# A three-layer kernel: work moved in the first half, the attention loop, the last Fourier batch and the first MLP block

## The diff under test

- First half: `up(2)` and `up(3)` go ahead of the transposes of q, ScalarE's copies of them one tile later; the transposes of k's maxima go ahead of `up(4)`, their spreading behind `down(2)`; one weight chunk is cast ahead of `xk_hi`.
- Loop and batch 0: in the second half of a batch ScalarE takes the relu of tile 7 ahead of one scaling and of `xr_hi`, VectorE divides its mixing accordingly; q's maxima go ahead of k's.
- Fourier stage: the load of `un` for block 0 is issued in batch 2, not batch 6; its statistics and root move to batches 3, 5 and 6; the four turns of block 0 are spread over the last token tiles, with other PSUM banks.
- First MLP block: the sixteen `add_form` of GpSimd were done four at each of the tiles 2 to 5; now each is done one tile ahead of the cast of its sum, and the sums are made at tiles 5 to 13 (before, 3 to 12).

```diff
@@ -390,7 +390,7 @@
     def sums_at_step(f):
-        per = (0, 0, 0, 1, 1, 2, 1, 2, 2, 1, 2, 2, 2)
+        per = (0, 0, 0, 0, 0, 1, 1, 2, 2, 2, 2, 2, 2, 2)
         return range(sum(per[:f]), sum(per[:f + 1])) if f < len(per) else range(0)
@@ -469,7 +469,7 @@
     def turn_bank(m, j):
-        return bank[(6, 7, 2, 3)[j] if m == 0 else 6 + j % 2]
+        return bank[(6, 7, 6, 2)[j] if m == 0 else 6 + j % 2]
 
@@ -752,13 +752,13 @@
                 store_u(b, q)
-                if q == 0 and b == B - 2:
-                    all_stored(sp, 2)
-                    load_un(0)
                 if b == 0 and q in (1, 2, 3, 4):
...
                     load_w1(A12, q - 1)
+                if b == 2 and q == 5:
+                    all_stored(sp, 1)
+                    load_un(0)
                 if b == 1 and q == 5:
@@ -975,20 +975,18 @@
             up(0)
-            if begin:
-                q_turn(0, range(3, 5))
-            elif beside and h == 0:
+            if beside and h == 0 and not begin:
                 k_max_turn(b + 1)
             up(1)
-            if begin:
-                q_turn(0, range(5, 6))
             for f in range(NF):
+                if begin and f == 2:
+                    k_max_turn(1)
                 if f + 2 < NF:
                     up(f + 2)
+                if begin and f < 2:
+                    q_turn(0, (range(3, 5), range(5, 6))[f])
                 if beside and h == 0:
-                    if begin and f == 2:
-                        k_max_turn(1)
-                    if f == (3 if begin else 0):
+                    if not begin and f == 0:
                         k_max_spread(b + 1)
@@ -1000,6 +998,8 @@
                 down(f)
+                if begin and f == 2:
+                    k_max_spread(1)
                 if begin and f in (4, 5):
@@ -1032,9 +1032,14 @@
                 if m == 0:
-                    pe.wait_ge(*((u_added, NT * (B - 1) + (j + 3)) if j < 2 else (ds_ready, NT * B - 1)))
+                    if j < 2:
+                        pe.wait_ge(u_added, NT * (B - 1) + (j + 3))
+                    elif j == 2:
+                        turned_away(pe, 0, 0)
+                    else:
+                        pe.wait_ge(ds_ready, NT * B - 1)
                 elif m == 1 and j < 2:
-                    turned_away(pe, 0, j)
+                    turned_away(pe, 0, 2 - j)
                 elif j < 2:
@@ -1099,8 +1104,10 @@
             for q in range(NT):
+                if last and q == NT - 2:
+                    turn(0, range(1))
                 if last and q == NT - 1:
-                    turn(0, range(1))
+                    turn(0, range(1, 3))
                 tokens(q)
@@ -1108,7 +1115,7 @@
             if last:
-                turn(0, range(1, NJ))
+                turn(0, range(3, NJ))
 
@@ -1148,8 +1155,8 @@
                         pe.wait_ge(ds_ready, NT * B)
-                        if j in (2, 3):
-                            turned_away(pe, 0, j)
+                        if j == 2:
+                            turned_away(pe, 0, 3)
                     mm = split3(bank[j][:], h[:, 0, j * P:(j + 1) * P], h[:, 1, j * P:(j + 1) * P], w[:, 0], w[:, 1], f == 0, f == NH - 1)
@@ -1294,8 +1301,8 @@
                 if h == 0:
-                    if begin and f < 2:
-                        q_turned(nc.scalar, 0, (range(3, 5), range(5, 6))[f])
+                    if begin and f in (1, 2):
+                        q_turned(nc.scalar, 0, (range(3, 5), range(5, 6))[f - 1])
                     if begin and f == 0:
@@ -1318,11 +1325,14 @@
                         q_turned(nc.scalar, b + 1, range(3 * (f - 2), 3 * (f - 1)))
-                    if f >= 4:
-                        scale_prev(b + 1, (f - 4) // 2, range(f % 2 * 2, f % 2 * 2 + 2))
+                    if f in (4, 5):
+                        scale_prev(b + 1, 0, range(2 * f - 8, 2 * f - 6))
                     if f == 6:
+                        scale_prev(b + 1, 1, range(1))
+                    if f == 7:
+                        scale_prev(b + 1, 1, range(1, 2))
                         mixed_hi_r(b + 1, 0)
-                    if f == NF - 1:
+                        scale_prev(b + 1, 1, range(2, NC))
                         mixed_hi_k(b + 1, 0)
@@ -1382,8 +1392,8 @@
                 chunk_hi(R_READY + c - 1)
+        chunk_hi(R_READY + NC - 1)
         first_hi_k()
-        chunk_hi(R_READY + NC - 1)
         half(0, 0, True)
@@ -1428,17 +1438,19 @@
                     unit_hi(b - 2)
-                if last and i == 3:
-                    roots(0)
             for q in range(NT):
-                if last and q == NT - 1:
+                if last and q == NT - 2:
                     act.wait_ge(g_lo_done, CLS * B)
                     turn_copy(0, range(1))
+                if last and q == NT - 1:
+                    turn_copy(0, range(1, 3))
                 q_copy(q)
+                if b == B - 2 and q == 4:
+                    roots(0)
                 if not last and q < CLS:
...
             if last:
-                turn_copy(0, range(1, NJ))
+                turn_copy(0, range(3, NJ))
 
@@ -1687,10 +1699,10 @@
             if h == 0 and beside:
+                if not isinstance(b, int):
+                    q_max(b + 1, 0)
                 if not begin:
                     k_part_max(b + 1)
-                if not isinstance(b, int):
-                    q_max(b + 1, 0)
             if h == 1 and beside:
@@ -1740,8 +1752,12 @@
                         q_norm(b + 1)
-                    if f >= 4:
-                        mix(b + 1, (f - 4) // 2, range(f % 2 * 2, f % 2 * 2 + 2))
+                    if f in (4, 5):
+                        mix(b + 1, 0, range(2 * f - 8, 2 * f - 6))
+                    if f == 6:
+                        mix(b + 1, 1, range(1))
+                    if f == 7:
+                        mix(b + 1, 1, range(1, NC))
                 if isinstance(b, int) and b == 0 and h == 0:
@@ -1834,11 +1850,12 @@
                 dve.tensor_tensor(nrm[:, 2], nrm[:, 2], nrm[:, 0], ALU.mult).then_inc(rstd_ready, 1)
-            if x == 4:
+            if x >= 4:
                 dve.wait_ge(rstd_ready, n + 1)
-                for j in range(NJ):
+                for j in range(NJ) if n else range(2 * x - 8, 2 * x - 6):
                     ins = dve.tensor_scalar(un[:, n % 2, j], un[:, n % 2, j], mv[:, j, 0:1], nrm[:, 2, j:j + 1], ALU.subtract, ALU.mult)
-                ins.then_inc(un_ready, 1)
+                if n or x == 5:
+                    ins.then_inc(un_ready, 1)
 
@@ -1861,15 +1878,19 @@
                         fold_class(dve, b + 1, i // 2 - 1)
-                if last and i < 3:
-                    norm(0, i)
-                if last and i in (4, 5):
-                    norm(0, i - 1)
+                if i == 7 and b in (3, 5):
+                    norm(0, (b - 3) // 2)
+                if i == 6 and b == B - 2:
+                    norm(0, 2)
+                if last and i in (1, 3, 5):
+                    norm(0, 3 + i // 2)
                 if i == 7 and b > 1 and b - 2 < EARLY and b % 2 == 0:
...
             for q in range(NT):
+                if last and q == NT - 2:
+                    turn_lo(0, range(1))
                 if last and q == NT - 1:
-                    turn_lo(0, range(NJ))
+                    turn_lo(0, range(1, NJ))
                 mix(b, q)
@@ -2097,12 +2118,11 @@
                         unit_lo(n)
-                if f in (2, 3, 4, 5):
-                    for k in range(4 * (f - 2), 4 * (f - 2) + 4):
-                        add_form(k)
                 for k in sums_at_step(f):
...
                         sum_lo(k)
+                for k in sums_at_step(f + 1):
+                    add_form(k)
 
```

## The program it belongs to

```python
q_s = exp(q - max(q, -1)); q_s /= sum(q_s, -1) + 1e-9
k_s = exp(k - max(k, 2));  k_s /= sum(k_s, 2) + 1e-9
x = merge_heads(q_s @ (k_s^T @ v))                 # 8 batches, 8 heads, 576 tokens, 64 wide
x_prev = shift_by_one_token(x)
k = relu((mu_k*x + (1-mu_k)*x_prev) @ w_k)          # 512 -> 1024
v = k*k @ w_v                                      # 1024 -> 512
x2 = sigmoid((mu_r*x + (1-mu_r)*x_prev) @ w_r) * v
u = x2 + real(fft(fft(x2, tokens), features))
un = (u - mean(u)) / sqrt(var(u) + 1e-6)
out = u + relu(un @ w_ch1) @ w_ch2                 # 512 -> 2048 -> 512
```

## The kernel as it stood

| what | value |
|---|---|
| median of 3 runs | 1594.7 us (1589.35 to 1596.21) |
| the profiled execution: time, span | 1588.01 us, 1586.1 us |
| TensorE matmuls busy | 1532.7 us (97%) |
| VectorE, ScalarE, GpSimd busy | 896.2, 601.1, 482.7 us |
| TensorE busy in 0 to 20 us | 3.07 us |
| in 40 to 60 us, with the granted clock | 15.63 us, 0.91 |
| in 60 to 80 us | 16.62 us, 0.91 |
| in 160 to 560 us (the loop) | 394.39 us, 1.00 |
| in 794 to 798 and 798 to 802 us (last Fourier batch) | 2.27 us, 0.86; 3.97 us, 0.71 |
| in 814 to 818 and 818 to 822 us (start of the MLP) | 1.86 us, 0.92; 4.00 us, 0.65 |
| in 840 to 850 us (first MLP block) | 5.36 us, 0.83 |

### One profiled run, no edit

One profiled execution on the slowest core, in us unless ns is written; L12 is line 12 of the kernel. 1 busy time (PEld: TensorE's weight loads), 2 busy tenths in 40 slices (PEclk: granted clock), 3 DMA queues, 4 the chain that ended last, 5 costly groups with the idle time before them and its releaser, 6 DMA issues.

```text
span 1586.1 us, 25974 instructions
## 1 busy us (share of the span) xinstructions
PE 1532.7 (97%) x9552; PEld 1380.5 (87%) x9552; DVE 896.2 (56%) x1589; ACT 601.1 (38%) x1108; POOL 482.7 (30%) x293
## 2 busy tenths in 40 slices
PE   4899999999999999999988999999999999999999
PEld 4799999999999999999976888888888888888887
DVE  6656464646464645488765658424952396236523
ACT  4555454555555554344423431321232222222121
POOL 3535151515151517567618322101210031001200
PEclk9999999999999999999999999999999999999999
DMA  9541505051414003477647975626562555236532
GB/s 194 120 118 33 121 30 119 30 119 33 115 38 111 30 30 98 142 266 229 207 164 257 401 258 198 226 94 210 190 231 98 174 200 196 94 127 232 193 128 77
DMA packets 197594, 235.22 MB, mean 148 GB/s; under 512 B 122565, under 2 KB 144262, under 8 KB 195462
## 3 DMA queue, kind: packets, MB, share of 16 engines
q1 hardware_dynamic: 196454, 234.09, 46.8%
q10 hardware_dynamic: 1056, 0.00, 0.0%
HBM read 173.23 MB, written 60.82 MB: 148 GB/s over the span
## 4 chain that ended last, share of the span: by engine, by line
PE 80%; DVE 7%; DMA 4%; issue 3%; POOL 2%; SPq 2%; ACT 2%; DVEq 0%; ACTq 0%; POOLq 0%
PE bank L328 25%; PE bank L330 24%; PE bank L329 24%; DMA u_scratch<-ub 3%; PE bank L898 2%; PE bank L925 1%; POOL xk_lo L2003 1%; POOL xr_lo L1998 1%; PE bank L1047 1%; PE bank L911 1%; DVE qmax L1573 1%; DVE kmix L1519 1%; DVE kmix L1521 1%; PE bank L1057 1%; DMA w_scratch<-w_split 1%
## 5 line engine op out<-in xcount | busy, mean ns | idle before, releaser
L328 PE MATMUL bank<-ring,h_split 128*128 128x512 f32 x576 | 225.6, 392 | 7.2 <-issue 6.5
L329 PE MATMUL bank<-ring,h_split 128*128 128x512 f32 x576 | 224.7, 390 | 0.0
L330 PE MATMUL bank<-ring,h_split 128*128 128x512 f32 x576 | 224.6, 390 | 0.0
L328 PE MATMUL bank<-uf,ring 128*128 128x512 f32 x512 | 202.3, 395 | 2.1 <-DVE uf L1854 2.1
L330 PE MATMUL bank<-uf,ring 128*128 128x512 f32 x512 | 200.0, 391 | 0.0
L329 PE MATMUL bank<-uf,ring 128*128 128x512 f32 x512 | 200.0, 391 | 0.0
L328 PE MATMUL bank<-sq_hi,wv_hi 128*128 128x288 f32 x512 | 161.0, 314 | 5.8 <-DVE sq_lo L1699 5.8
L328 PE MATMUL bank<-xk_hi,wk_hi 128*128 128x288 f32 x512 | 159.5, 312 | 7.2 <-DVE sq_lo L1699 5.5
L2121 POOL TENSOR_TENSOR unT<-unT 128x1024 f32<-128x1024 f32 x16 | 39.5, 2482 | 401.6 <-DVE uf L1912 305.7
L1704 DVE SCALAR_TENSOR_TENSOR bank<-bank,relu 128x288 f32<-128x288 f32 x128 | 59.1, 462 | 168.9 <-ACT relu L1294 168.7
L330 PE MATMUL bank<-xk_hi,wk_lo 128*128 128x288 f32 x512 | 152.9, 299 | 0.0
(11 more groups left out here) (203 smaller groups left out, 3612.9 us busy)
## 6 DMA issues: line engine op xcount, KB each, us to landing
ring<-w_scratch SPq DMA_DIRECT2D x176, 512.0 KB, 4.0
w_scratch<-ring SPq DMA_DIRECT2D x28, 512.0 KB, 7.0
kn<-in_k SPq DMA_DIRECT2D x64, 144.0 KB, 3.3
vn<-in_v SPq DMA_DIRECT2D x64, 144.0 KB, 3.7
x_scratch<-x2o SPq DMA_DIRECT2D x64, 144.0 KB, 2.0
x2f_scratch<-x2f SPq DMA_DIRECT2D x32, 288.0 KB, 2.6
x2fT<-x2f_scratch SPq DMA_DIRECT2D x8, 1152.0 KB, 7.4
u_scratch<-ub SPq DMA_DIRECT2D x48, 192.0 KB, 4.5
```

The lines of the kernel that those rows point to most:

```text
L328: nc.tensor.matmul(out_, l_hi, r_hi, start=first, stop=False)
L329: nc.tensor.matmul(out_, l_hi, r_lo, start=False, stop=False)
L330: return nc.tensor.matmul(out_, l_lo, r_hi, start=False, stop=last)
```

## Measured

About level: a run takes 0.48% less time than it did.

The changed kernel took 1586.0 us in the median of 7 runs (1578.7 to 1587.9), the kernel before 1590.1 us on the same chip. The ratio is 0.9952, with a 95% interval of 0.9929 to 0.9976: about 0.5% faster, against 1.3% forecast. The profiled executions have nearly the same span, 1586.1 us before and 1585.8 us after, but that of before (1588.0 us, mean granted clock 0.994) is as quick as the quickest run of its kernel, and that of after (1587.9 us, 0.988) is the slowest of its seven, of which the quickest, 1578.7 us, had 0.994. A comparison of the two traces therefore shows less gain than the medians do. All waits of TensorE together are 49.9 us before and 44.7 us after, while its matmuls, the same ones, are busy for 1532.7 and 1537.6 us: what the waits gave was lost again to a lower clock.

The account below looks back on a forecast made before the run. TensorE sets the time, its matmuls busy for 1532.7 of 1586.1 us, so only waits and low clock can be won. Gains of 6 + 5 + 5 + 5 = 21 us take 1594.7 to 1573.7, say 1574 us, range 1563 to 1587.

Parts of the forecast that it names:

- First half: Up to 80 us: filling the wait for q, earlier maxima of k and regained clock win 6 us of some 10.
- Loop: Loop and batch 0: shorter TensorE waits at each batch's last tile, and some tenths each from q's maxima, make 5 us.
- its limit: At each batch's last tile the remainder of xr lands at 206.08 us, so only 0.6 of 0.98 us can be had.
- Fourier end: End of the Fourier stage: fewer waits for y_lo and before the MLP, with the clock regained, win 5 us.
- The two moves that it counted: Fourier end: moving un's load removes 2.4 us; turning three of four tiles early wins 1.5 of 2.1 us before the MLP.
- First MLP block: Spreading GpSimd's additions removes the 4.6 us gap, with a smaller one later and part of the low clock: 5 us.
- The other side: First MLP block: late sums and GpSimd hold TensorE 2 to 3 us in nine tiles, about 1604 us; chance of slower 0.03.

Follow-up runs that it names:

- both edits: The changed kernel with q's last transposes put ahead of down(0) and the statistics of un in batches 4 and 5: 1572.6 us, ratio 0.9864 of before.

## Looking back

### Why the prediction was wrong

The main cause: the change removed most of the waits it was aimed at, and it made two new ones, each behind a transfer, that with the low clock after them gave back about 13 us of the gain. One kept a load in the DMA queue's list waiting for a turn (a transpose of q) that had been moved later; the other made VectorE wait for a load in the middle of the Fourier stage, and a low clock of TensorE followed. With q's last turn put ahead of `down(0)` again, the statistics of `un` moved from batches 3 and 5 to 4 and 5, and everything else as changed, the kernel took 1572.6 us, 0.9864 of the time before; as changed it took 1586.0 us, 0.9952. The forecast was 1574 us, from a gain of 21 us. That 1572.6 is near it is in part luck: between the profiled executions the mended kernel gains 15.6 us and not 21, since the first half gives almost nothing even when mended, and its trace lacks a low clock in the first MLP block that the other traces of the changed order have.

- **First half, forecast 6 us gained; measured 5.1 us lost.** This step failed. It took the turns of q for work that could fill a gap at no cost, and did not ask who waits for the last of them. The DMA queue does: the next q's load, with four chunks of w_v behind it, was issued at 59.4 us instead of 52.0, ScalarE stood 9.05 us for a chunk, TensorE 6.23 us. With the last turn put early, the first half ended at 90.3 us, against 96.1 and, in a second trace with this half as changed, 93.3; the late turn thus cost 3 to 6 us, depending on which trace is taken, as the clock from 50 to 60 us was 0.66 in the one and 1.00 in the other. But 90.3 is only 0.7 us ahead of the kernel before (91.0), and the old order with the rest changed gave 90.1: the 6 us were not there at all, although the longest wait on the squares, forecast to shrink as k's maxima come earlier, fell from 3.4 to 1.8 us once the turn was early. The wait of 2.4 us for q did go, but `down(0)` then stood 3.1 us for the remainder of a chunk of w_v. VectorE's remainders had come under GpSimd's work, and one took 3.82 us that had taken 0.69.
- **Loop, forecast 5 us gained; measured 4.7 us gained.** This step held, with its limit: the 0.98 us at the last tile of each batch went, and six waits for the remainder of xr, 3.8 us in all, came in their place. That is 0.64 us each where 0.38 had been reckoned; the waits of 0.32 us that went with q's maxima made up for it. The waits listed fall by 3.0 us; the other 1.7 us of the gain stand in no wait of the list.
- **Fourier end, forecast 5 us gained; measured 2.1 us lost.** The two moves that it counted worked in part: in 780 to 830 us the waits for y_lo fell from 2.4 to 0.5 us, and the one ahead of the MLP from 2.1 to 1.7 us, where 0.6 was forecast. The step failed in reading the moved load and the moved statistics as free. The load now lands at 727.5 us in batch 3, VectorE waits 1.80 us for it, TensorE 1.16 us, and then runs 15.3 us at a clock of 0.55. With the statistics in batches 4 and 5 the stage took 156.1 us instead of 162.4, and 154.2 in the trace with q's last turn early as well; before, it took 160.3. So the moves are worth 4 to 6 us without the wait. The drop goes with the wait: in the two traces that had it (1.2 us for ds, with the changed and with the old first half) the clock fell, and in the four without it, that of the kernel before among them, it stayed at 1.00 from 720 to 760 us. That a wait need not bring a low clock is seen elsewhere: the 1.7 us ahead of the MLP were followed by a clock of 1.00 in two of the five traces with the moved turns. The Trainium skill, "TensorE: Matmul & The Clock Gate", section "What's actually happening", has the clock set by how busy the engine has lately been; the traces agree in so far as the drop comes after idle time, and here it lasted through 15.3 us of busy time.
- **First MLP block, forecast 5 us gained; measured 2.9 us gained.** The mechanism was right and the size off. The gap of 4.6 us went, and from 840 to 850 us TensorE is busy for all 10 us instead of 5.4. But with sixteen additions spread over nine tiles, a part of them comes late, and VectorE meets them: scaling un took 5.77 us for four tiles at 895 us (before, 3.87 us at 898 us), and TensorE then stood 2.90 us for h_split, with a low clock behind it. In the trace in which no low clock followed this wait, the stage gained 4.5 us. The forecast took only a part of the low clock as regained, and did not count a new one.
- **The other side** (sums late to DRAM, 2 to 3 us a tile in the first MLP block) did not come: one wait of 2.9 us, not nine.

VectorE was slowed beside GpSimd. The Trainium skill, "SBUF — State Buffer", section "Who interferes with whom", says that a VectorE instruction with two SBUF inputs contends with a GpSimd one that reads SBUF, since its second input comes through the shared read interface. A remainder with two such inputs took 3.82 us while GpSimd worked without a break from 45.0 to 52.3 us, and 0.69 us with the old order of the first half, where GpSimd rested for most of it; that agrees. Whether the slow scaling of un has the same cause was not tested.

### What to carry to other kernels

Before an instruction is moved later, list all that waits for it, the DMA queue's list first: a queue that works in order passes the delay to every load behind, wanted or not. When work with a transfer ahead of it moves to an earlier place, check that the load has landed there, since one late load on an engine in the middle of a chain can cost TensorE the wait and a stretch at half the clock. A sum over the waits that are removed is not the gain: what was hidden behind them takes from it (with both edits the waits from 20 to 100 us fell from 11.2 to 9.7 us, and the first half ended 0.4 us earlier), and the clock adds to it or takes from it by several us. Compare stages between traces with the clock of each beside them, as two traces of one kernel can differ by more than the step that is sought.

### What the runs showed of the hardware

A pause of TensorE of 1.16 us was followed by 15.3 us at a granted clock of 0.55, although the engine was busy throughout; the stage took about 6 us longer by the two together (162.4 against 156.1 us). The same did not happen after every pause: after 2.9 us of waiting at one place of the first MLP block the clock fell in four traces and stayed at 1.00 in a fifth, and with a wait of 3.1 us near 50 us, in the first half, it was 0.66 from 50 to 60 us in one trace and 1.00 in another. Times go with this: the changed kernel's seven runs had mean clocks of 0.988 to 0.994 and times of 1587.9 to 1578.7 us, while those of the kernel with both edits had 0.994 to 0.998 and lay within 6.1 us. A VectorE subtraction of 128x512 elements with both inputs in SBUF took 3.81 to 3.82 us beside GpSimd's work in all four traces with this order, and 0.69 us in the two with the old order, where GpSimd rested for most of it.
